# Strided attention heads in five units of six or seven residues a batch, with q and k loaded in token order

## What was changed

The strided heads of a batch become five units, of seven, seven, six, six and six residues modulo 32, 18 tokens each (126 or 108 rows). Their q and k are loaded like those of the local heads, in six tiles of 96 tokens in order. TensorE turns each tile over once (12 jobs a batch, local and strided), and ScalarE's copy out of PSUM sorts the tokens by residue into `qk_stride`, where the strided heads of the whole batch stay. `jobs_of` says after which unit which job is done; the strided scores of a batch wait for its twelfth job. v of a strided unit is loaded by one transfer a head. The mask is made of two selections on GpSimd in place of bit operations on VectorE. The loops over batches of all engines are unrolled.

```diff
-CLASSES = 8
-CT = S // CLASSES
-UNITS = TILES + CLASSES
+GROUPS = [(0, 7), (7, 7), (14, 6), (20, 6), (26, 6)]
+UNITS = TILES + len(GROUPS)
 NU = B * UNITS
+JOBS = 2 * TILES
+NJ = B * JOBS
 QKB = 7
 VB = 7
-LEAD = 4
-QK_AHEAD = QKB + LEAD - 1
-QSB = 4
+FIRST_JOBS = 4
...
-        qk_class = a("qk_class", [P, QSB, 4, CT])
+        qk_stride = a("qk_stride", [P, 4, S])
         qk_in = a("qk_in", [QT, QKB, 2, HL * DH])
         v_local = a("v_local", [P, TILES, HL, DV])
-        v_class = a("v_class", [P, CLASSES, HL, DV])
+        v_class = a("v_class", [P, len(GROUPS), HL, DV])
...
             if j >= TILES:
-                return False, j - TILES, CT, CT, mask_stride
+                n = GROUPS[j - TILES][1] * STEPS
+                return False, j - TILES, n, n, mask_stride
             return True, j, QT, P, mask_first if j == 0 else mask_local
 
 
+        def jobs_of(n):
+
+            j, b = n % UNITS, n // UNITS
+            if n < 4:
+                return {0: [4, 5], 1: [6, 7], 2: [8, 9], 3: [10, 11, 12]}[n]
+            now = [b * JOBS + j + 8] if j <= 3 else []
+            return now + ([(b + 1) * JOBS + j - 3] if j >= 3 and b + 1 < B else [])
...
-            def load_qk(b, j, w, wait=True):
-                local, t, nq, _, _ = unit(j)
+            def load_qk(w, wait=True):
+                b, i = divmod(w, JOBS)
+                t, first = i % TILES, i // TILES * HL
+                if wait:
+
+                    sp.wait_ge(qkT_ready, w - (QKB - 1))
+                for n, src in enumerate((q, k)):
+                    rows = src[b, first:first + HL, t * QT:(t + 1) * QT, :].rearrange("h p d -> p h d")
+                    dst = qk_in[:, w % QKB, n, :].rearrange("p (h d) -> p h d", h=HL)
+                    sp.dma_start(dst, rows).then_inc(qk_loaded[w % QKB], 16)
+
+            def load_v(n, wait=True):
+                b, j = divmod(n, UNITS)
+                local, t, _, nk, _ = unit(j)
+                if wait:
+
+                    sp.wait_ge(attn_ready, n - VB + 1)
                 if local:
-                    rows = [src[b, 0:HL, t * QT:(t + 1) * QT, :].rearrange("o h p d -> p (o h) d") for src in (q, k)]
+                    rows = v[b, 0:HL, key0(t):key0(t) + P, :].rearrange("h p d -> p h d")
+                    sp.dma_start(v_rows(j)[0:nk, :, 0:DH], rows).then_inc(v_loaded[j], 16)
                 else:
-                    rows = [class_rows(src[b, HL:H, :, :], t) for src in (q, k)]
-                rows = [pinned(src) for src in rows]
-                if wait:
-
-                    sp.wait_ge(qkT_ready, w - (QKB - 1))
-                for n in range(2):
-                    dst = qk_in[0:nq, j % QKB, n, :].rearrange("p (h d) -> p h d", h=HL)
-                    sp.dma_start(dst, rows[n]).then_inc(qk_loaded[j % QKB], 16)
-
-            def load_v(b, j, n, wait=True):
-                local, t, _, nk, _ = unit(j)
-                if local:
-                    rows = v[b, 0:HL, key0(t):key0(t) + P, :].rearrange("o h p d -> p (o h) d")
-                else:
-                    rows = class_rows(v[b, HL:H, :, :], t)
-                rows = pinned(rows)
-                if wait:
-
-                    sp.wait_ge(attn_ready, n - VB + 1)
-                sp.dma_start(v_rows(j)[0:nk, :, 0:DH], rows).then_inc(v_loaded[j], 16)
+                    r, size = GROUPS[t]
+                    for h in range(HL):
+                        rows = v[b, HL + h, :, :].rearrange("(a r) d -> r a d", r=STRIDE)[r:r + size, :, :]
+                        sp.dma_start(v_rows(j)[0:nk, h, 0:DH], rows).then_inc(v_loaded[j], 16)
...
             for w in range(QKB):
-                if w == TILES:
-
-                    sp.wait_ge(v_zero, 1)
-                load_qk(ONE(0), w, w, wait=False)
-                if w:
-                    load_v(ONE(0), w - 1, w - 1, wait=False)
-            load_v(ONE(0), QKB - 1, QKB - 1, wait=False)
-            for w in range(QKB, QK_AHEAD + 1):
-                load_qk(ONE(0), w, w)
-            with sp.Fori(0, B - 1) as b:
-                for j in range(1, UNITS + 1):
-                    loads(lambda o: ONE(b + o), b * UNITS + j, j)
+                load_qk(w, wait=False)
+                if w and w <= TILES:
+                    load_v(w - 1, wait=False)
...
+            sp.wait_ge(v_zero, 1)
+            for w in range(QKB, 10):
+                load_qk(w)
+            load_v(TILES, wait=False)
+            for w in range(10, 15):
+                load_qk(w)
+            for n in range(1, NU):
+                if 6 <= n + 5 < NU:
+                    for w in jobs_of(n + 5):
+                        if w >= 15:
+                            load_qk(w)
+                if n + VB - 1 < NU:
+                    load_v(n + VB - 1)
...
-            def store(b, j, n):
+            def store(n):
+                b, j = divmod(n, UNITS)
                 local, t, nq, _, _ = unit(j)
 
                 pool.wait_ge(attn_copied, n + 1)
-                rows = X.rearrange("(b s) d -> b s d", b=B)[slice(b, b + 1) if isinstance(b, int) else bass.ds(b, 1)]
                 if local:
-                    dst = rows[:, t * QT:(t + 1) * QT, 0:HL * DH].rearrange("o s d -> (o s) d")
+                    dst = X[b * S + t * QT:b * S + (t + 1) * QT, 0:HL * DH]
                 else:
-                    dst = rows[:, :, HL * DH:D].rearrange("o (i c) d -> c (o i) d", c=CLASSES)[t]
-                pool.dma_start(dst, x_out[0:nq, j % XO, :]).then_inc(x_stored[j % XO], 16)
-
-            def scale_max(j, n):
-                _, _, nq, _, _ = unit(j)
-                r = j % 2
+                    r, size = GROUPS[t]
+                    dst = X[b * S:(b + 1) * S, HL * DH:D].rearrange("(a r) d -> r a d", r=STRIDE)[r:r + size, :, :]
+                pool.dma_start(dst, x_out[0:nq, n % XO, :]).then_inc(x_stored[n % XO], 16)
...
-            def copy_qkT(j, w, first=False):
-
-                local, t, nq, _, _ = unit(j)
+            def copy_qkT(w):
+
+                b, i = divmod(w, JOBS)
+                t = i % TILES
                 act.wait_ge(qkT_ready, w + 1)
-                if not first:
-
-                    act.wait_ge(scores_ready, w - QSB + 1)
-                src = ps[:, j % 2, 0:4 * nq].rearrange("p (c s) -> p c s", c=4)
-                dst = qk_local[:, :, t * QT:(t + 1) * QT] if local else qk_class[:, t % QSB, :, :]
+                if b:
+
+                    act.wait_ge(scores_ready, (b - 1) * UNITS + min(t + 2, TILES) if i < TILES else b * UNITS)
+                src = ps[:, w % 2, 0:4 * QT]
+                if i < TILES:
+                    src = src.rearrange("p (c s) -> p c s", c=4)
+                    dst = qk_local[:, :, t * QT:(t + 1) * QT]
+                else:
+                    n = QT // STRIDE
+                    src = src.rearrange("p (c a r) -> p c a r", c=4, a=n)
+                    dst = qk_stride[:, :, :].rearrange("p c (r a) -> p c a r", a=STEPS)[:, :, t * n:(t + 1) * n, :]
                 act.activation(dst, src, ACT.Copy).then_inc(qkT_copied, 1)
...
+            for w in range(FIRST_JOBS):
+                copy_qkT(w)
+            exps(0)
+            for n in range(NU):
+                if n + 1 < NU:
+                    exps(n + 1)
+                for w in jobs_of(n):
+                    copy_qkT(w)
...
-            def transpose_qk(b, j, w, first=False):
-                _, _, nq, _, _ = unit(j)
-                pe.wait_ge(qk_loaded[j % QKB], b * (32 * UNITS // QKB) + (j // QKB + 1) * 32)
-                if not first:
+            def transpose_qk(w):
+                pe.wait_ge(qk_loaded[w % QKB], (w // QKB + 1) * 32)
+                if w >= 2:
 
                     pe.wait_ge(qkT_copied, w - 1)
                 for n in range(2):
                     for pair in range(2):
-                        col = (n * 2 + pair) * nq
-                        last = nc.tensor.transpose(ps[:, j % 2, col:col + nq],
-                                                   qk_in[0:nq, j % QKB, n, pair * P:(pair + 1) * P],
-                                                   ident[0:nq, 0:nq])
+                        col = (n * 2 + pair) * QT
+                        last = nc.tensor.transpose(ps[:, w % 2, col:col + QT],
+                                                   qk_in[:, w % QKB, n, pair * P:(pair + 1) * P], ident[0:QT, 0:QT])
                 last.then_inc(qkT_ready, 1)
...
-            def scores(j, n):
+            def scores(n):
+                b, j = divmod(n, UNITS)
                 local, t, nq, nk, mask = unit(j)
 
-                pe.wait_ge(qkT_copied, n + (2 if local and t == 0 else 1))
-                if not (isinstance(n, int) and n < 2):
+                pe.wait_ge(qkT_copied, b * JOBS + (max(t, 1) + 1 if local else JOBS))
+                if n >= 2:
 
                     pe.wait_ge(probs_ready, n - 1)
+                if n == TILES:
+                    pe.wait_ge(stride_masks, 1)
...
```

(231 more changed lines are left out.)

24 lines of the change are left out of this document (7 added, 17 removed).

## The program it belongs to

```python
pos = np.arange(S)                      # S = 576
rel = pos[:, None] - pos[None, :]
mask_local = (rel >= 0) & (rel < 32)
mask_strided = (rel >= 0) & (pos[None, :] % 32 == pos[:, None] % 32)
# heads 0 to 3 take mask_local, heads 4 to 7 mask_strided
scores = np.where(mask, q @ k.T / np.sqrt(64), -1e9)
attn = softmax(scores)
x = attn @ v                            # then heads side by side: (2304, 512)
x = moe(x)                              # argmax gate, relu(x @ w1[e]) @ w2[e], times two gates
out = (silu(rms(x) @ w_gate) * (rms(x) @ w_val)) @ w_out
```

## The kernel as it stood

| | before |
|---|---|
| time, median of 3 | 932.6 us |
| profiled execution, its own time | 933.05 us |
| profiled execution, span | 931.4 us |
| PE busy | 919.7 us (99%) |
| DVE busy | 461.9 us (50%) |
| ACT busy | 326.3 us (35%) |
| POOL busy | 287.3 us (31%) |
| granted TensorE clock | 1.00 |

### Its profile

The page is one execution under the profiler, slowest core; times in us unless marked ns, Lnnn a source line. Parts: engine busy times, 40 slices in busy tenths (PEclk is TensorE's granted clock), DMA queues, the critical chain, the costliest instruction groups (busy, mean ns, idle before and its releaser), DMA issues.

```text
span 931.4 us, 16886 instructions
## 1 busy us (share of the span) xinstructions
PE 919.7 (99%) x5639; PEld 805.8 (87%) x5640; DVE 461.9 (50%) x756; ACT 326.3 (35%) x765; POOL 287.3 (31%) x310
## 2 busy tenths in 40 slices
PE   9999998999999999999999999999999999999998
PEld 6888874888888888888899999999999999999997
DVE  5888879954616477473165243333333333233222
ACT  4666671444444444444332121112122122121111
POOL 2333353467758688774200000100010011001000
PEclk9999999999999999999999999999999999999999
DMA  7777882756436266354030000100010010000000
GB/s 162 179 184 176 218 283 92 259 169 216 136 123 225 89 216 224 119 179 142 29 130 4 20 23 1 46 11 11 23 34 11 23 34 34 0 0 23 12 1 34
DMA packets 94070, 90.77 MB, mean 97 GB/s; under 512 B 65712, under 2 KB 66160, under 8 KB 94032
## 3 DMA queue, kind: packets, MB, share of 16 engines
q1 hardware_dynamic: 82336, 63.49, 23.1%
q0 software_dynamic: 7808, 19.96, 6.5%
q10 hardware_dynamic: 3888, 6.85, 2.0%
HBM read 74.24 MB, written 16.02 MB: 97 GB/s over the span
## 4 chain that ended last, share of the span: by engine, by line
PE 97%; DVE 2%; ACT 1%; issue 0%; DVEq 0%; ACTq 0%
PE ps L1655 32%; PE ps L1683 16%; PE ps L1573 15%; PE ps L1554 15%; PE ps L1411 4%; PE ps L1385 3%; PE ps L1395 2%; PE ps L1585 2%; PE ps L1361 2%; PE ps L1527 1%; PE ps L1375 1%; PE ps L1467 1%; PE ps L1632 1%; PE ps L1349 1%; PE ps L1455 1%
## 5 line engine op out<-in xcount | busy, mean ns | idle before, releaser
L1655 PE MATMUL ps<-n_t,arena 128*128 (+1 forms) x1728 | 312.8, 335 | 0.0
L1655 PEld LDWEIGHTS ps<-n_t,arena 128*128 128x128 f32 x1728 | 303.4, 188 | 6.1
L1683 PE MATMUL ps<-arena,u_split 128*128 128x512 f32 x639 | 160.5, 395 | 0.0
L1554 PE MATMUL ps<-arena,x_t 128*128 x600 | 142.7, 393 | 1.0 <-ACT x_t L834 1.0
L1573 PE MATMUL ps<-arena,h_t 128*128 x600 | 143.3, 394 | 0.1
L1683 PEld LDWEIGHTS ps<-arena,u_split 128*128 128x128 f32 x639 | 117.9, 188 | 21.8 <-issue 0.2
L1554 PEld LDWEIGHTS ps<-arena,x_t 128*128 128x128 f32 x600 | 110.8, 188 | 23.2 <-issue 1.4
L1573 PEld LDWEIGHTS ps<-arena,h_t 128*128 128x128 f32 x600 | 111.0, 188 | 23.0 <-issue 0.3
L1268 DVE TENSOR_TENSOR act_u<-act_u,ps 128x384 f32<-128x384 f32 x72 | 39.7, 552 | 178.2 <-ACT act_u L927 178.2
L1066 DVE TENSOR_TENSOR arena<-stage,arena 128x2048 fp32r<-128x2048 f32 x39 | 119.2, 3058 | 1.3
L1063 DVE CAST arena<-stage 128x2048 fp32r<-128x2048 f32 x39 | 56.3, 1444 | 100.4 <-PE ps L1573 98.6
(11 more groups left out here) (195 smaller groups left out, 916.6 us busy)
## 6 DMA issues: line engine op xcount, KB each, us to landing
stage<-in_moe_w_dram SPq DMA_DIRECT2D x30, 1024.0 KB, 5.2
y_slots<-y_out ACTq DMA_DIRECT2D x25, 256.5 KB
x_g<-x_rows SPq DMA_DIRECT2D x18, 256.0 KB, 6.6
v_local<-in_v_dram SPq DMA_DIRECT2D x24, 128.0 KB, 2.8
stage<-in_moe_w_gate_dram SPq DMA_DIRECT2D x3, 1024.0 KB, 4.9
stage<-in_moe_w_val_dram SPq DMA_DIRECT2D x3, 1024.0 KB, 5.0
stage<-in_moe_w_out_dram SPq DMA_DIRECT2D x3, 1024.0 KB, 5.1
qk_in<-in_q_dram SPq DMA_DIRECT2D x24, 96.0 KB
```

The costliest lines, as they stand in the source:

```text
L1554: last = mm_(ps[:, f, :], x_t[:, pa, cc, :], arena[:, bass.ds(off + col, 512)], start=cc == 0 and n == 0, stop=cc == KD - 1 and n == 2)
L1655: last = mm_(ps[:, 2 * n + j % 2, 0:MT], arena[:, col:col + P], rows, start=cc == 0 and i == 0, stop=cc == KD - 1 and i == 2)
L1683: last = mm_(ps[:, 4 + t, :], u_split[:, j % 2, pa, t * P:(t + 1) * P], arena[:, at + pb * CH:at + pb * CH + 512], start=j == 0 and i == 0 ...
```

## Measured

Change in run time: +3.0%.

The changed kernel is slower: 959.4 us (median of 4, 957.3 to 964.0) against 932.65 us, a ratio of 1.0295 (95% interval 1.0275 to 1.0315). The forecast was 922 us.

A forecast was written before the change was run, and what follows sets the result against it. The prediction took TensorE to bound the attention, so that fewer units save their steps: 932.6 us less 12 us over four batches plus 1.5 us for the first batch gives 922 us, expected between 916.5 and 928.5 us.

The forecast's parts named there:

- the prediction's only price for the loads: Attention loads: DMA share would rise from 0.73 to 0.82; transfers might become what units wait for.
- the 25.4 us put down for TensorE: Attention batch of changed kernel: local and strided units plus 0.4 us, 25.8 us, or 25.4 with a lower local average.
- The rival that the prediction gave: Attention loads: same bytes in small packets in less time; 29 us a batch, about 936 us; slower had chance 0.09.
- and not 3.0: Attention: a batch of units would save 3.0 us from 28.43 us, four batches 12 us.
- 10.5 us net: Whole kernel: 12 us saved in four batches against 1.5 us added in the first batch.
- The strided steps: Strided units in attention: estimated at 2.5 us with seven residues and 2.35 us with six.
- The local step of 2.23 us: Local units in attention: step taken from the kernel before, six a batch at 2.23 us each.
- 0.4 us was put down for the twelfth: Turning over q and k: twelve jobs, one more than there are units, about 0.4 us a batch.
- VectorE stays below TensorE: Attention: VectorE's reduction and copy some 0.68 us each at 126 rows, a step of about 2.1 us.
- the 1.5 us forecast for them: First batch: all twelve jobs loaded, turned and copied before the first strided unit, adding 1.5 us.
- From the experts on: After attention: everything from the gate logits on was to keep its length.

## Review

### Why the prediction was wrong

**Main cause.** The change slows the kernel because SyncE's DMA queue, which issues every load of q, k and v, becomes the slowest engine of the attention. v of a strided unit goes from one issue of 0.31 us to four of about 0.75 us. Measured in the changed kernel, a strided unit takes the queue 4.16 us and a local one 1.6 us, and the twelfth pair of q and k 1 us more: 5 x 4.16 + 6 x 1.6 + 1 = 31.4 us a batch, where TensorE needs 27.25. With two of the four issues moved to GpSimd and nothing else changed, the kernel took 931.3 us in place of 959.4; with one transfer a unit of the same bytes, its rows unsorted, 928.8 us. The old kernel with nothing but its v of the strided units split by head went from 932.4 to 954.1 us. In the changed kernel the queue issued from 0.8 to 139.6 us and in that time waited 7.2 us for TensorE, and only then came to the loads of the attention's rows for the gate logits; the kernel before came to them at 114.2 us, and the changed one with one transfer a unit at 109.5 us.

**The clock.** In the changed kernel TensorE itself waited for k only 3.4 us in all. One of these waits, 2.15 us up to 39.64 us, came before a stretch at half clock: from 42 to 76 us it was granted 0.50, and a step took 4.4 us in place of 2.3. This looks like the larger loss, eight steps of 2 us, but the trace gives it a bound. The queue could use TensorE's slow stretch to work off its list. Had TensorE never made it wait, it would have come to the loads of the logits at most 7.2 us sooner, of the 30.1 us by which it was later than with one transfer a unit. The rest is issuing. The old kernel with v split by head agrees: its clock fell for less time (0.989 in the mean of the execution, where the changed kernel has 0.976), and yet its queue came to these loads at 138.6 us, almost as late. This share was read from the traces, with the length of an issue taken as it is; no run held the clock up with the queue full.

**The step that failed** is the prediction's only price for the loads: that the DMA share of 0.73 would rise to 0.82 and leave room, with trouble only if small packets in less time ran the transfers short. Bytes and packets were never short: q and k landed 2.6 and 3.0 us after their issue, with one transfer a unit 2.5 and 2.8 us. The share fell to 0.65 (80 to 100 us), and rose to 0.83 at 60 to 80 us without harm once the queue was clear. That v would come in one transfer a head was seen and named, but its issues were not added up: the trace of the kernel before showed about 0.3 to 0.5 us an issue (medians 0.31 for strided v, 0.32 for q, 0.42 for k), and the issues of v went from 14 to 26 a batch, six issues a strided unit in place of three. At the 0.52 us from one issue of q or k to the next in the changed kernel, that is 3.1 us a strided unit and 5 x 3.1 + 6 x 1.6 + 1 = 26 us a batch, already more than the 25.4 us put down for TensorE; the form of the access, two strides in DRAM, made each issue of v 0.75 us and the batch 31.4. The rival that the prediction gave, 936 us by transfers that units wait for, had the right symptom with the wrong cause and too small a price, and a chance of 0.09 for any slower outcome.

**The gain was mis-sized too.** A batch saves 28.43 - 27.25 = 1.2 us of TensorE with the queue clear, and not 3.0: 4.7 us in four batches, of which the 928.8 us show 3.6, where 10.5 us net were forecast. The strided steps were sized well (2.3 to 2.5 us, where 2.5 and 2.35 were forecast). Two terms were missed. The local step of 2.23 us, taken from the kernel before, had a transpose of q and k of 72 rows in it (0.42 us in the timeline) and now has one of 96 (0.50); it measures 2.31 to 2.41 us. And once a batch the strided scores wait for the last copy of q and k, behind two of the twelve transposes in one step: that step is 3.49 us (75.41 to 78.90), 1.2 us more than a plain one, where 0.4 us was put down for the twelfth. Sorting in that copy takes 0.89 us against 0.49; without it the kernel gained 2.0 us.

**What held.** VectorE stays below TensorE, with reduction and copy at 0.68 us each for 126 rows. The twelve transposes that the first strided unit needs cost about the 1.5 us forecast for them: with one transfer a unit the step into the first strided scores is 4.2 us, 1.9 us more than a plain one, and the two before it 2.6 us each, 2.5 us in all, of which the later batches pay 1.2 us too. From the experts on the kernel lost only 0.6 us.

### What to carry to other kernels

Count each issuing queue as an engine: issues a stage times the time of one, gaps between them included, and compare with the stage's period, before any sum of bytes. A layout that needs one more dimension in a load can pay in issues, and in longer ones, as here. When the DMA share falls while the compute engines wait for loads, look at the issuer; here moving some issues to an engine with time to spare gave back 28.0 us, where the leanest form of these loads gave 30.5.

### What the runs showed of the hardware

An issue on SyncE's queue cost 0.32 us (v of 126 or 108 consecutive tokens, four heads), 0.39 us (126 or 108 rows with one stride, one head), 0.48 us (q or k, 96 rows, four heads) and 0.75 us (7 or 6 residues by 18 steps, one head), so not by bytes nor by rows alone. What came before it counts too: with one transfer a unit, v right behind another issue took 0.45 to 0.47 us (22.16 to 27 us), and after a pause 0.31 to 0.32 us. On GpSimd an issue of the form with residues took 0.62 us. The Trainium skill, "DMA: Bandwidth & Descriptors", section "Why a DMA increments its semaphore by 16 and not by 1", says that a transfer is spread over the largest number of DMA engines up to 16 that divides the slowest dimension on both sides. By that rule the form with residues would get 7 or 6 engines and the one-stride form 14 or 12; no row here shows the engines of one transfer, so whether this makes the longer issue stays open.

Moving 40 issues to another engine was worth 28 us. The Trainium skill, the same page, section "Issuing engines are not separate DMA queues", says that issuing from several engines saves only the issuers' time, "which is usually small relative to the DMA itself". The mechanism agrees with the trace; the size does not hold here, since the issuer was the bottleneck.

ScalarE's copy out of PSUM took 887 ns when it wrote single fp32 values 72 bytes apart and 490 ns when it wrote them in a row. The Trainium skill, "SBUF — State Buffer", section "Door 1: The DMA port swizzle", says that accesses which cross to a new 16-byte line each time pay a penalty; the two copies, in a ratio of 1.8, agree with that in direction, but no run separates this cause from others that a stride may bring.
